# A fused attention and two-layer MLP kernel: one-ramp gate, earlier keys, reordered weight loads, and another order at the start of layer 2

### Which function is being tuned?

```python
# gated linear attention: batch 4, 8 heads, 768 steps, head dim 48
state = alpha[:, :, t, :, None] * state + einsum('bhd,bhe->bhde', k[:, :, t], v[:, :, t])
y[:, :, t] = einsum('bhd,bhde->bhe', q[:, :, t], state)
# then two layers on 3072 tokens, d_model 384, d_ff 2048
h = x @ w_in;  g = where(h >= 1, h, where(h <= -1, 0, (h + 1)**2 / 4));  x = g @ w_out   # layer 1
h = x @ w_in2; g = h * cos(h);                                         out = g @ w_out2  # layer 2
```

### Which lines change?

The gate of layer 1 was a copy of `h` and a ramp on ScalarE, and min-multiply and max on VectorE. Now one ramp, `a = relu(h/4 + 1/4)`, is read straight from PSUM and frees the bank; VectorE forms `min(a, 1/2) * a` and takes the maximum with `a - 1/4`, which is a quarter of the gate, and the evacuation multiplies by 4. ScalarE's order in a layer-1 step has the high part of `g` last. In the prologue the keys (`dve_prep_x`) are prepared two chunks ahead and `dve_prep_p` comes before the states; the guards of chunk 1 come behind chunk 0's `act_kt`. SyncE's order puts weight loads and reloads of the prologue earlier, and the constants are loaded from ScalarE's queue. Where layer 2 begins, `pe_h` goes three ahead, the last three weight splits move into steps 98 to 100, the output of the last tile of layer 1 is evacuated before the split of `g`, and the table for the sine is loaded by a small activation ahead of the steps.

```diff
         def sp_load_raw(sp, g):
             m = g % 2
             if g >= 2:
-                sp.wait_ge(sem["kq"], 2 * (g - 1))
+                sp.wait_ge(sem["qi"], g - 1)
                 sp.wait_ge(sem["gd"], GUARDS * (g - 1))
             sp.dma_start(raw_sb[:, m, 0:D_COLS], raw[g, :, 0:D_COLS]).then_inc(sem[f"la{m}"], 16)
             sp.dma_start(raw_sb[:, m, D_COLS:], raw[g, :, D_COLS:]).then_inc(sem[f"lb{m}"], 16)
...
             dve.wait_ge(sem[f"lb{m}"], 16 * (g // 2 + 1))
             if g >= 2:
                 dve.wait_ge(sem["sc"], g - 1)
-            dve.tensor_tensor(kx_sb[:, m, :], k_raw(m), dec_sb[:, 0, :], ALU.mult).then_inc(sem["kq"], 1)
+            dve.tensor_tensor(kx_sb[:, m, :], k_raw(m), dec_sb[:, 0, :], ALU.mult).then_inc(sem["kx"], 1)
 
         def dve_prep_p(dve, g):
             m = g % 2
...
                 dve.wait_ge(sem["y"], g - 1)
             q = q_raw(m).rearrange("r (p c n) -> r p c n", p=PAIRS, c=2)
             dve.tensor_tensor(qi_sb[:, m, :, :, 0:SUB], q, dec_sb[:, 1, :].rearrange("r (p c n) -> r p c n", p=PAIRS, c=2),
-                              ALU.mult).then_inc(sem["kq"], 1)
+                              ALU.mult).then_inc(sem["qi"], 1)
 
         def act_guard(act, g, i):
             m = g % 2
...
 
         def pe_scores(pe, g):
             m = g % 2
-            pe.wait_ge(sem["kq"], 2 * (g + 1))
+            pe.wait_ge(sem["kx"], g + 1)
+            pe.wait_ge(sem["qi"], g + 1)
             if g < 2:
                 pe.wait_ge(sem["id_set"], g + 1)
             if g >= 1:
...
                     name, count = lo_done(j)
                     pe.wait_ge(s[name], count)
                 if m >= 1:
-                    pe.wait_ge(s["hc"], m)
+                    pe.wait_ge(s["ar"], m)
                 pe_hidden(pe, j, t % 2, H_BANK).then_inc(s["h"], 1)
             else:
                 i = m - STEPS
...
                     mm.then_inc(s["ob"], 1)
             mm.then_inc(s["o"], 1)
 
-        def act_copy_relu(act, s, m):
+        def act_ramp(act, s, m):
             act.wait_ge(s["h"], m + 1)
             if m >= 2:
                 act.wait_ge(s["gm"], m - 1)
-            act.activation(h_sb[:, m % 2, :], ps[:, H_BANK, :], ACT.Copy).then_inc(s["hc"], 1)
-            act.wait_ge(s["hc"], m + 1)
-            act.activation(a_sb[:, m % 2, :], h_sb[:, m % 2, :], ACT.Relu, bias=HALF, scale=0.5).then_inc(s["ar"], 1)
+            act.activation(a_sb[:, m % 2, :], ps[:, H_BANK, :], ACT.Relu, bias=QUARTER, scale=0.25).then_inc(s["ar"], 1)
 
         def dve_gate(dve, s, m):
             dve.wait_ge(s["ar"], m + 1)
-            dve.scalar_tensor_tensor(a_sb[:, m % 2, :], a_sb[:, m % 2, :], 1.0, a_sb[:, m % 2, :], ALU.min, ALU.mult)\
+            dve.scalar_tensor_tensor(h_sb[:, m % 2, :], a_sb[:, m % 2, :], 0.5, a_sb[:, m % 2, :], ALU.min, ALU.mult)\
                 .then_inc(s["ss"], 1)
             dve.wait_ge(s["ss"], m + 1)
             if m >= 2:
                 dve.wait_ge(s["gh"], m - 1)
-            dve.tensor_tensor(g_sb[:, m % 2, :], h_sb[:, m % 2, :], a_sb[:, m % 2, :], ALU.max).then_inc(s["gm"], 1)
+            dve.scalar_tensor_tensor(g_sb[:, m % 2, :], a_sb[:, m % 2, :], 0.25, h_sb[:, m % 2, :], ALU.subtract, ALU.max)\
+                .then_inc(s["gm"], 1)
 
         def act_g_hi(act, s, m):
             act.wait_ge(s["gm"], m + 1)
...
                 o_done(act, s, t, k)
                 if t >= 1:
                     act.wait_ge(s["x2st"], 16 * t)
-                act.activation(o_hl[:, 0, k, :].bitcast(F32R), ps[:, O_BANK + k, :], ACT.Copy).then_inc(s["ohi"], 1)
+                act.activation(o_hl[:, 0, k, :].bitcast(F32R), ps[:, O_BANK + k, :], ACT.Copy, scale=4.0)\
+                    .then_inc(s["ohi"], 1)
 
         def dve_evac1(dve, s, t):
             for k in range(KT):
                 dve.wait_ge(s["ohi"], KT * t + k + 1)
-                dve.tensor_tensor(o_hl[:, 1, k, :].bitcast(F32R), ps[:, O_BANK + k, :], o_hl[:, 0, k, :], ALU.subtract)\
-                    .then_inc(s["olo"], 1)
+                dve.scalar_tensor_tensor(o_hl[:, 1, k, :].bitcast(F32R), ps[:, O_BANK + k, :], 4.0, o_hl[:, 0, k, :],
+                                         ALU.mult, ALU.subtract).then_inc(s["olo"], 1)
 
         def act_evac2(act, s, t):
             for k in range(KT):
...
             pe_h(pe, s, 0)
             pe_h(pe, s, 1)
             for n in range(2 * STEPS):
-                if n + 2 < 2 * STEPS:
+                if n <= STEPS:
                     pe_h(pe, s, n + 2)
+                if STEPS <= n < 2 * STEPS - 3:
+                    pe_h(pe, s, n + 3)
                 if slots is not None:
                     slots(pe, n)
                 pe_o(pe, s, n)
...
 
         def act_mlp(act, s, urgent=None, later=None):
             for m in range(STEPS):
-                act_copy_relu(act, s, m)
+                act_ramp(act, s, m)
                 if evacuated(m) is not None:
                     act_evac1(act, s, evacuated(m))
                 if urgent is not None:
                     urgent(act, m)
-                act_g_hi(act, s, m)
                 if m + EARLY_W < FT:
                     act_w_hi(act, s, m + EARLY_W)
                 if m >= STEPS - FT + 3:
                     act_w_hi(act, s, FT + m - (STEPS - FT + 3))
                 if later is not None:
                     later(act, m)
-            for J in range(2 * FT - 3, 2 * FT):
-                act_w_hi(act, s, J)
+                act_g_hi(act, s, m)
+            act.activation(table_sb[:, 1:2], table_sb[:, 0:1], ACT.Sin)
             for m in range(STEPS, 2 * STEPS):
                 act_turn(act, s, m)
+                if evacuated(m) == TILES - 1:
+                    act_evac1(act, s, TILES - 1)
                 if m > STEPS:
                     act_g_hi(act, s, m - 1)
-                if evacuated(m) == TILES - 1:
-                    act_evac1(act, s, TILES - 1)
                 act_sin(act, s, m)
                 if evacuated(m) is not None and evacuated(m) >= TILES:
                     act_evac2(act, s, evacuated(m) - TILES)
+                if STEPS + 2 <= m < STEPS + 5:
+                    act_w_hi(act, s, 2 * FT - 5 + m - STEPS)
             act_g_hi(act, s, 2 * STEPS - 1)
             act_evac2(act, s, TILES - 1)
 
...
                     w_lo(dve, s, FT + m - (STEPS - FT + 3))
                 if later is not None:
                     later(dve, m)
-            for J in range(2 * FT - 3, 2 * FT):
-                w_lo(dve, s, J)
-            if judge is not None:
-                judge(dve)
             for m in range(STEPS, 2 * STEPS):
                 dve_frac(dve, s, m)
+                if evacuated(m) == TILES - 1:
+                    dve_evac1(dve, s, TILES - 1)
                 if m > STEPS:
                     dve_g_lo(dve, s, m - 1)
-                if evacuated(m) == TILES - 1:
-                    dve_evac1(dve, s, TILES - 1)
                 dve_g2(dve, s, m)
+                if STEPS + 2 <= m < STEPS + 5:
+                    w_lo(dve, s, 2 * FT - 5 + m - STEPS)
+                if judge is not None and m == STEPS + 6:
+                    judge(dve)
                 if flag is not None and m == STEPS + 2 * FT:
                     flag(dve)
...
         @block.sync
         def _(sp):
             sp_load_raw(sp, 0)
-            sp.dma_start(id_sb[:, :], consts[0:ROWS, SUB:]).then_inc(sem["id_in"], 16)
-            sp.dma_start(tri_sb[:, :], consts[:, 0:SUB]).then_inc(sem["tri_in"], 16)
+            sp_load_raw(sp, 1)
             sp_load_v(sp, 0)
-            sp_load_raw(sp, 1)
+            sp_load_w(sp, sem, 0)
             sp_load_v(sp, 1)
-            sp_load_w(sp, sem, 0)
             sp_load_raw(sp, 2)
             sp_load_w(sp, sem, 1)
+            sp_load_v(sp, 2)
             sp_load_raw(sp, 3)
-            sp_load_v(sp, 2)
             sp_load_w(sp, sem, 2)
+            sp_load_v(sp, 3)
             sp_load_raw(sp, 4)
+            sp_load_w(sp, sem, 3)
             sp_store_y(sp, 0)
-            sp_load_v(sp, 3)
             sp_load_x(sp, sem, 0, 64)
-            sp_load_w(sp, sem, 3)
+            sp_load_v(sp, 4)
             sp_load_raw(sp, 5)
-            sp_load_v(sp, 4)
+            sp_load_w(sp, sem, 4)
+            sp_load_v(sp, 5)
+            sp_load_raw(sp, 6)
             sp_store_y(sp, 1)
             sp_load_x(sp, sem, 1, 128)
-            sp_load_w(sp, sem, 4)
-            sp_load_raw(sp, 6)
-            sp_load_v(sp, 5)
             sp_load_w(sp, sem, 5)
+            sp_load_w(sp, sem, 6)
             sp_load_v(sp, 6)
             for m in range(STEPS):
+                if m + 7 < FT:
+                    sp_load_w(sp, sem, m + 7)
                 if m - 2 in SLOT_C and SLOT_C[m - 2] % 2 == 1:
                     ht = SLOT_C[m - 2] // 2
                     sp_store_y(sp, ht)
...
                     sp_load_raw(sp, SLOT_A[m] + 2)
                 if m - 1 in SLOT_B and SLOT_B[m - 1] + 2 < CHUNKS:
```

(34 more changed lines are left out.)

### Where does the old version spend its time?

How to read it: one execution, slowest core, us unless ns; L and a number is a source line. 1 busy time by engine, 2 the same in 40 slices (tenths; PEclk the granted TensorE clock), 3 DMA queues, 4 the chain that set the end, 5 groups by cost and what they waited for, 6 DMA issues and landing times.

```text
span 942.9 us, 16165 instructions
## 1 busy us (share of the span) xinstructions
PE 882.9 (94%) x6444; PEld 713.5 (76%) x6444; DVE 622.9 (66%) x1048; ACT 486.6 (52%) x887; POOL 19.1 (2%) x20
## 2 busy tenths in 40 slices
PE   6568699999999999999999989999999999999997
PEld 5446477777777777778888768888888888888885
DVE  6958578777877767776567665556655565556653
ACT  5545455455654655654466544454544444544543
POOL 1011000000000000000000000000000000000000
PEclk7579899999999999999999989999999999999999
DMA  6663542513332441330245230100200200200001
GB/s 205 200 199 108 142 126 72 170 58 109 119 98 78 160 128 41 109 116 31 68 151 167 84 134 1 67 34 1 101 1 1 100 1 17 85 1 0 34 1 37
DMA packets 47489, 79.13 MB, mean 84 GB/s; under 512 B 3376, under 2 KB 31024, under 8 KB 45872
## 3 DMA queue, kind: packets, MB, share of 16 engines
q1 hardware_dynamic: 47408, 78.03, 25.9%
HBM read 54.43 MB, written 23.59 MB: 83 GB/s over the span
## 4 chain that ended last, share of the span: by engine, by line
PE 60%; DVE 14%; ACT 12%; issue 9%; DMA 4%; SPq 1%; ACTq 0%; DVEq 0%
PE ps L393 30%; PE ps L428 28%; DVE a_sb L444 3%; ACT a_sb L440 3%; DVE g_sb L449 3%; ACT h_sb L438 2%; DVE dec_sb L232 2%; ACT junk L249 2%; ACT junk L254 2%; DMA x_dram<-y_hl 1%; DVE g_hl L459 1%; DMA x_hl<-x_dram 1%; ACT g_hl L455 1%; DMA w_raw<-w 1%; PE ps L269 1%
## 5 line engine op out<-in xcount | busy, mean ns | idle before, releaser
L393 PE MATMUL ps<-x_hl,w_hl 128*128 128x512 f32 x1728 | 431.5, 394 | 28.8 <-ACT h_sb L438 24.0
L428 PE MATMUL ps<-g_hl,w_hl 128*128 128x512 f32 x1728 | 430.4, 394 | 5.7 <-DVE o_hl L505 5.2
L393 PEld LDWEIGHTS ps<-x_hl,w_hl 128*128 128x128 f32 x1728 | 324.5, 190 | 108.9 <-issue 21.8
L428 PEld LDWEIGHTS ps<-g_hl,w_hl 128*128 128x128 f32 x1728 | 322.2, 188 | 76.7 <-DVE g_hl L459 6.8
L455 ACT ACTIVATE g_hl<-g_sb 128x512 fp32r<-128x512 f32 x192 | 120.6, 628 | 157.8 <-DVE g_sb L449 154.0
L459 DVE TENSOR_TENSOR g_hl<-g_sb,g_hl 128x512 fp32r<-128x512 f32 x192 | 132.0, 688 | 41.1 <-ACT g_hl L455 40.3
L466 ACT ACTIVATE h_sb<-ps,bias 128x512 f32<-128x512 f32 x96 | 66.2, 690 | 138.2 <-PE ps L393 137.8
L472 DVE TENSOR_SCALAR a_sb<-h_sb 128x512 f32<-128x512 f32 x96 | 40.9, 426 | 145.2 <-ACT h_sb L466 145.2
L444 DVE SCALAR_TENSOR_TENSOR a_sb<-a_sb 128x512 f32<-128x512 f32 x96 | 66.3, 691 | 65.5 <-ACT a_sb L440 63.6
L480 ACT ACTIVATE h_sb<-a_sb 128x512 f32<-128x512 f32 x96 | 60.7, 632 | 66.3 <-DVE a_sb L475 66.3
L486 DVE TENSOR_TENSOR g_sb<-ps,h_sb 128x512 f32<-128x512 f32 x96 | 66.4, 692 | 9.8 <-ACT h_sb L480 0.7
(11 more groups left out here) (49 smaller groups left out, 352.7 us busy)
## 6 DMA issues: line engine op xcount, KB each, us to landing
w_raw<-w SPq DMA_DIRECT2D x32, 384.0 KB, 4.5
raw_sb<-raw SPq DMA_DIRECT2D x24, 448.0 KB, 4.1
x_dram<-y_hl SPq DMA_DIRECT2D x48, 192.0 KB, 3.0
x_hl<-x_dram SPq DMA_DIRECT2D x12, 768.0 KB, 5.0
x_dram<-o_hl SPq DMA_DIRECT2D x6, 1536.0 KB, 6.1
x_hl<-x_dram SPq DMA_DIRECT2D x6, 1536.0 KB, 6.5
v_sb<-v_in SPq DMA_DIRECT2D x24, 256.0 KB, 4.5
raw_sb<-raw SPq DMA_DIRECT2D x24, 228.4 KB, 3.0
```

What stands on the lines that cost most here:

```text
L393: mm = pe.matmul(ps[:, bank, :], w_hl[:, j, a, k * P:(k + 1) * P], x_hl[:, slot, c, k, :], start=k == 0 and i == 0, stop=k == KT - 1 and i ...
L428: mm = pe.matmul(ps[:, O_BANK + k, :], w_hl[:, j, a, DM + k * P:DM + (k + 1) * P], g_hl[:, m % 3, c, :], start=j == 0 and i == 0, stop=j = ...
```

### How fast was the old version?

| | |
|---|---|
| time of the profiled execution | 944.75 us |
| its span | 942.9 us |
| busy: TensorE / its weight loads / VectorE / ScalarE | 882.9 / 713.5 / 622.9 / 486.6 us |
| mean granted TensorE clock | 0.968 |
| 20 to 60 us (prologue): TensorE busy, granted clock, DMA share | 23.37 of 40 us, 0.50 and 0.56, 0.71 and 0.82 |
| 60 to 100 us: TensorE busy | 31.02 of 40 us |
| 100 to 120 us: TensorE busy, granted clock | 14.32 of 20 us, 0.83 |
| 120 to 440 us (rest of layer 1's steps with a chunk in them): TensorE busy | 310.53 of 320 us |
| 440 to 540 us: TensorE busy | 100.00 of 100 us |
| 540 to 600 us (layer 2 begins): TensorE busy, granted clock | 54.81 of 60 us, 0.94 |
| 600 to 900 us: TensorE busy | 300.00 of 300 us |
| layer 1, one step on ScalarE: L438 copy, L440 ramp, L455 high part | 0.581, 0.725, 0.628 us |
| layer 1, one step on VectorE: L444 and L449 gate, L459 low part | 0.691, 0.692, 0.688 us |
| L218 and L232, the two scans of a chunk on VectorE | 1.218, 1.230 us |

### Faster or slower?

Change in run time: -2.8%.

With the change the kernel takes 915.66 us (914.29 to 916.31, 4 runs) against 941.88 us before (940.31 to 944.10, 4 runs beside them): ratio 0.9718, 95% interval 0.9695 to 0.9741. The profiled span fell from 942.9 to 913.9 us, the mean granted clock rose from 0.968 to 0.975.

A forecast was written before the change was run, and what follows sets the result against it. TensorE was taken as always busy from 440 to 540 and 600 to 900 us, so only four waiting stretches could shrink: 7.5 + 10 + 4.5 + 4.5 = 26.5 us, giving 915.3 us; predicted 915 us, range 905 to 927.

The forecast's parts named there:

- Where layer 2 begins: Switch to layer 2: TensorE's idle and slow groups cost about 8.0 us; all but half a us returns, 7.5 us.
- Steps 0 to 14: Layer 1 from 60 to 120 us: TensorE idles 14.7 us; 10 us comes back, with the clock.
- the rival: Weight-load follow-up: ScalarE's new order or lighter load removed the wait; no wait over 2 us, 915 to 917 us.
- Steps 14 to 68: Layer 1 from 120 to 440 us: TensorE idles 9.5 us; 4.5 us comes back.
- Prologue: Before layer 1: keys prepared ahead hide some of the 1.82 us of scores per chunk; 4.5 us gained.
- The way to a slower kernel: Layer 1: 0.14 us longer bank hold in 96 steps, loads delaying it 15 us; about 944 us; slower 0.03.

### Why the forecast of 915 us held, and which of its terms did not

Two things made most of the gain, each shown by undoing it alone: the weight loads of layer 1's early steps no longer stand behind a store and its reload and go one step further ahead (with both put back the kernel takes 928.67 us, ratio to the kernel before 0.9834 instead of 0.9718, 10.9 us more), and ScalarE takes the gate from PSUM in one ramp without the copy (with the copy back 922.83 us, ratio 0.9781, 5.9 us more). The third is the order of ScalarE and VectorE where layer 2 begins (put back 922.05 us, ratio 0.9772, 5.1 us more). The measured 915.66 us lies 0.4 us from the sum of 915.3 us, but that is partly luck: the prologue gave 3.9 us less than its term, and layer 1's later steps 3.4 us more. (The terms below are read from one profile before and one after, whose spans lie 29.0 us apart; the medians lie 26.2 us apart.)

- **Where layer 2 begins: forecast 7.5 us, measured 8.1 us.** The reasoning was that ScalarE stood still in front of a weight split that waits for the last output matmuls, that the evacuation came late behind it, and that TensorE idled 5.19 us and then ran slowly. It held. With ScalarE's and VectorE's old order there, and the extra hidden group kept, TensorE waited 3.16 us (5.2 less the 2.04 us of that group) and the next two groups took 3.30 and 2.87 us instead of 2.20. The low clock after the wait adds to it: after 3.16 us of idle two groups took 1.7 us longer than their 4.08 us, after 5.19 us 2.7 us. Behind the 5.19 us the granted clock was 0.50, the 1.2 GHz level, from 546.77 to 550.70 us, and 1.00 from 553.60 us; from 540 to 600 us it was 0.94 before the change and is 1.00 after. The Trainium skill ("TensorE: Matmul & The Clock Gate", Part 1: The HAM clock gate) says that the slow clock is the default state and activity releases it; the trace agrees, since the group behind 5.19 us of idle took 4.18 us, the next 2.99 us and the third 2.22 us. How much of the 8.1 us the extra group gave is not shown: it was not taken away alone.
- **Steps 0 to 14: forecast 10 us, measured 11.2 us.** The single 8.5 us wait was rightly read as a weight tile that SyncE issued only after a store's landing. With the weight loads back behind the store, and one step later, no tile was issued between 76.96 and 96.50 us, ScalarE waited 13.09 us for one, TensorE idled 9.5 us, the granted clock from 100 to 120 us fell from 1.00 to 0.74, and these steps took 12.9 us more. ScalarE's other order, which was the rival, was not needed: with the high part of g split early again the longest wait was 2.2 us. (The forecast drew the line to the next term at 120 us, which is step 8 of the kernel before; cut there, the two terms are 11.7 and 7.4 us.)
- **Steps 14 to 68: forecast 4.5 us, measured 7.9 us.** The term was too small, and half of its reason was wrong. Right: ScalarE's missing copy; with the copy back these steps take 4.35 us more. Wrong: that it helps to put the high part of g last, behind weight splits and guards (ScalarE's passes over a chunk's inputs that only test their bounds). With the single ramp in place and the high part early, as it was, the kernel is 3.4 us faster in these steps (260.19 against 263.60 us), and the three waits of 0.9 us for the bank vanish. The 3.4 us arise at the four evacuations of layer 1's output alone: just ahead of each VectorE stands 1.64 us for the high part (0.04 us with it early), then works for 10 to 11 us without a pause and comes late to the gates that follow. Only with the copy still there does the later place seem to gain (267.95 against 271.52 us, of which 0.9 us is a wait for a reload).
- **Prologue: forecast 4.5 us, measured 0.6 us.** This is the step that failed: layer 1 starts from 52.04 to 54.05 us in the five profiles with this prologue, against 52.63 us before. The forecast counted 0.9 us for each of four chunks and 1.5 us at the start, and took off 0.6 us because the DMAs were 71 to 82% busy. VectorE did get ahead as forecast: the masks of chunk 3 start at 31.50 instead of 35.95 us. The DMAs took it back in two places. VectorE waited 1.08 and 0.56 us for the load of chunk 5 (and one scan took 2.32 instead of 1.22 us), so y of chunk 3 was split only 1.4 us earlier than before. And three loads (a weight tile, v of chunk 5, and 676 KB of chunk 6) were now issued ahead of the store of y, the DMAs were full (share 1.01 from 35 to 45 us, 0.83 before the change), and 5.8 us instead of 4.8 us lay between the store and its reload. Splitting y of chunk 3 earlier alone moved the store 2.7 us forward and its reload only 0.4 us, and the time stayed (915.85 us, ratio 0.9721). With these loads behind the reload too, and y of chunk 4 split earlier as well, 4.9 us lay between store and reload and layer 1 started at 48.63 instead of 52.04 us, so 4.0 us of the forecast 4.5 us were there to be had. The allowance was taken from the DMAs' share in the old order; the new order itself filled the stretch that the store has to pass.
- **The end: not forecast, measured 0.9 us** (3.0 us after step 103 less the 2.04 us counted above). Before the change TensorE waited 0.53 us for the input of the last output groups; with hidden groups three ahead that wait is gone. A further 0.3 us after the last matmul lies within what that stretch varies by.
- **The way to a slower kernel** was that the bank is held through a ramp instead of a shorter copy, and that crowded loads delay layer 1 by 15 us. The bank is held 0.10 us longer (the ramp from PSUM takes 0.681 us on average, the copy took 0.581 us), yet the waits for the bank in steps 14 to 68 fell from 7.2 us (15 waits) to 2.7 us (3 waits): what counted was when ScalarE got to the bank, not how long it read it. The loads did crowd the store, but layer 1 started no later than before (52.04 against 52.63 us).

### What carries over to other kernels?

A DMA order that one engine issues is a chain: a load that nothing holds up still waits when it stands behind a store that waits for data, so put loads with a free buffer first, but not so many that a store on the path to the next stage must pass through full DMAs; look at the DMA share of just those microseconds. Where TensorE waits for an engine's turn at a bank, one instruction less in each step (0.58 us here) was worth more (4.35 us or more in 54 steps) than another order, and an order that seemed to help with that instruction (up to 3.6 us) hurt without it (3.4 us): judge orders again after each removal, and look for the steps in which another engine has no slack. Account for a forecast by stretch, since a sum can be right with its terms wrong.

### What did the hardware show that was not expected?

VectorE's scan of 112x512 took 1.217 us in the median before the change and never over 1.523 us; after the change three took from 2.320 to 2.878 us and one 1.58 us. Two rows of VectorE and one of GpSimd in the changed kernel:

```profile
25.52 1.21 DVE L232 TENSOR_TENSOR_SCAN dec_sb<-raw_sb,pat_sb 112x512 f32<-112x512 f32 x1
...
32.40 2.32 DVE L232 TENSOR_TENSOR_SCAN dec_sb<-raw_sb,pat_sb 112x512 f32<-112x512 f32 x1
...
31.83 1.81 POOL L388 TENSOR_TENSOR w_hl<-w_raw,w_hl 128x768 fp32r<-128x768 f32 x1 [13.69 <-ACT w_hl L384]
```

The long scan began 0.57 us after a weight split on GpSimd and ended 1.08 us after it, about a scan's own time; so it looks as if it got going only when GpSimd was done. The Trainium skill ("SBUF — State Buffer", SBUF: two separate sides) describes this: a VectorE instruction with two SBUF inputs and a GpSimd instruction that reads SBUF take the shared ports one at a time, each for its whole length. The rows agree; no run moved the split away. It is not new with the change: before it three shorter VectorE instructions beside a split on GpSimd were lengthened, one from 0.69 to 2.16 us, by 4.1 us in all; after it seven, four of them scans, by 9.0 us, up to 1.7 us each (2.878 less 1.217 us). The forecast had no term for it, and how much of it reached the kernel's time is not shown.
